# GpSimd issues the stores and raw loads of the second MLP's operands; the first pass spreads its stores

**Trace summary.** One profiled execution on the slowest core, in us unless ns is written; L12 is line 12 of the kernel. 1 busy time (PEld: TensorE's weight loads), 2 busy tenths in 40 slices (PEclk: granted clock), 3 DMA queues, 4 the chain that ended last, 5 costly groups with the idle time before them and its releaser, 6 DMA issues.

```text
span 1673.5 us, 28982 instructions
## 1 busy us (share of the span) xinstructions
PE 1606.4 (96%) x11028; PEld 1573.9 (94%) x11028; DVE 1103.4 (66%) x1603; ACT 783.9 (47%) x1257; POOL 438.3 (26%) x582
## 2 busy tenths in 40 slices
PE   6999988999999999999999999999999999999999
PEld 5999887899989989998999999999999999999999
DVE  5444655576586659466645868679579588588585
ACT  2222333344344435344423556466475575575563
POOL 7867865203550453146135000000000000000000
PEclk9999999999999999999999999999999999999999
DMA  7799799889989998998899888778778788778685
GB/s 197 247 305 300 263 342 336 299 286 340 343 311 305 351 334 293 321 348 294 305 365 329 295 297 284 247 294 289 257 284 281 249 303 282 262 295 276 235 289 170
DMA packets 152330, 489.50 MB, mean 292 GB/s; under 512 B 18048, under 2 KB 67712, under 8 KB 123136
## 3 DMA queue, kind: packets, MB, share of 16 engines
q1 hardware_dynamic: 134368, 457.76, 78.7%
q10 hardware_dynamic: 17824, 29.89, 5.6%
HBM read 406.32 MB, written 81.26 MB: 291 GB/s over the span
## 4 chain that ended last, share of the span: by engine, by line
PE 57%; DMA 21%; POOL 9%; issue 4%; DVE 3%; SPq 0%; ACT 0%; POOLq 0%; DVEq 0%; ACTq 0%
PE banks L823 10%; PE banks L824 10%; PE banks L825 10%; PE banks L801 9%; PE banks L802 9%; PE banks L803 8%; DMA ring<-w_in_split 5%; DMA w_in_split<-prep_b 4%; DMA w_out_split<-prep_a 3%; POOL raw L589 3%; DMA w_in_split<-prep_a 2%; DMA out_dram<-y 2%; POOL prep_early L598 2%; DMA w_out_split<-prep_b 1%; POOL prep_early L596 1%
## 5 line engine op out<-in xcount | busy, mean ns | idle before, releaser
L801 PE MATMUL banks<-combo_hi,ring 128*128 128x384 f32 x1512 | 517.4, 342 | 40.0 <-DMA ring<-w_in_split 30.9
L803 PE MATMUL banks<-combo_hi,ring 128*128 128x384 f32 x1512 | 508.8, 336 | 0.0
L802 PE MATMUL banks<-combo_lo,ring 128*128 128x384 f32 x1512 | 508.6, 336 | 0.0
L823 PE MATMUL banks<-split_hi,ring 128*128 128x384 f32 x1092 | 366.5, 336 | 7.9 <-DVE split_lo L1524 3.6
L825 PE MATMUL banks<-split_hi,ring 128*128 128x384 f32 x1092 | 365.0, 334 | 0.0
L824 PE MATMUL banks<-split_lo,ring 128*128 128x384 f32 x1092 | 364.9, 334 | 0.0
L801 PEld LDWEIGHTS banks<-combo_hi,ring 128*128 128x128 f32 x1512 | 286.2, 189 | 48.5 <-DMA ring<-w_in_split 35.5
L1057 ACT ACTIVATE chain<-banks 128x384 f32<-128x384 f32 x324 | 156.7, 488 | 302.1 <-PE banks L803 300.8
L802 PEld LDWEIGHTS banks<-combo_lo,ring 128*128 128x128 f32 x1512 | 286.5, 190 | 0.0
L803 PEld LDWEIGHTS banks<-combo_hi,ring 128*128 128x128 f32 x1512 | 286.3, 189 | 0.0
L1524 DVE TENSOR_TENSOR split_lo<-g,split_hi 128x768 fp32r<-128x768 f32 x234 | 230.4, 989 | 38.5 <-ACT split_hi L1134 36.6
(11 more groups left out here) (121 smaller groups left out, 2020.4 us busy)
## 6 DMA issues: line engine op xcount, KB each, us to landing
ring<-w_out_split SPq DMA_DIRECT2D x119, 1024.0 KB, 6.4
ring<-w_in_split SPq DMA_DIRECT2D x108, 1024.0 KB, 6.8
ring<-w_in_split SPq DMA_DIRECT2D x108, 768.0 KB, 6.9
ring<-w_out_split SPq DMA_DIRECT2D x35, 512.0 KB, 4.9
raw<-pieces_dram SPq DMA_DIRECT2D x136, 128.0 KB, 5.3
tile_in<-q_k_dram ACTq DMA_DIRECT2D x44, 384.0 KB, 6.3
w_in_split<-weights SPq DMA_DIRECT2D x36, 256.0 KB, 3.7
w_in_split<-prep_early SPq DMA_DIRECT2D x36, 256.0 KB, 3.7
```

Of the source, the lines that this page charges most:

```text
L801: pe.matmul(ps, w_lo, hi, start=first and k == 0, stop=False, skip_group_check=more)
L802: pe.matmul(ps, w_hi, lo, start=False, stop=False, skip_group_check=more)
L803: last = pe.matmul(ps, w_hi, hi, start=False, stop=k == 1, skip_group_check=more)
L823: pe.matmul(ps[:, j, :], w_lo, hi, start=first and k == 0, stop=False, skip_group_check=more)
```

**Old kernel.**

- median of 3 runs: 1677.22 us (1673.49 to 1678.72)
- the profiled execution: 1675.34 us, its span 1673.5 us
- TensorE (PE) matmul busy: 1606.4 us, 96%
- VectorE (DVE), ScalarE (ACT), GpSimd (POOL) busy: 66%, 47%, 26%
- DMA: 489.5 MB, mean 292 GB/s
- granted clock of TensorE, mean: 0.995

**Computes.**

```python
# attention in chunks of 64 keys, per batch (8), head (8), sequence 576, head size 64
scores = q_c @ k_c.T / sqrt(64);  attn = softmax(scores);  x = attn @ v_c      # x: 4608 x 512
# first MLP, d_ff 1536
x = (sigmoid(x @ w_gate) * (x @ w_val)) @ w_out
# second MLP, d_ff 2048: g(h) = h if h >= 1, 0 if h <= -1, else (h + 1)^2 / 4
out = g(x @ w_in) @ w_out2
```

**Patch.** The 112 operands of the second MLP are stored by GpSimd, each right after its split, and the raw loads of their pieces are issued by GpSimd too, with semaphores of their own (`raw2_loaded`). SP no longer stores anything after pass 0 for the preparation. In pass 0 SP's remaining 26 stores follow the ring loads at one each, two where n is divisible by 8, instead of two and one in turn.

```diff
+        raw2_loaded = [sem(f"raw2_loaded{b}") for b in range(4)]
...
             def store_prepared(at):
                 piece, i = made_of(at)
-                more = piece + 1 < PIECES
+                more = piece + 1 < PIECES_1
...
                     if p == 0 and prepared < MADE_1:
-                        many = min(2 if n % 3 else 1, MADE_1 - prepared)
-                    elif 0 < p < MLP1 - 1 and 5 <= n < 29:
-                        many = 1 if n % 4 else 2
-                    elif p == MLP1 - 1 and 6 <= n < 28:
-                        many = 1
-                    else:
-                        many = 0
-                    for _ in range(many):
-                        store_prepared(prepared)
-                        prepared += 1
+                        for _ in range(1 if n % 8 else 2):
+                            store_prepared(prepared)
+                            prepared += 1
...
+            def load_raw(piece, b):
+                pool.dma_start(raw[:, b, :], pieces[piece, b, :, :]).then_inc(raw2_loaded[b], DMA)
+
             def prepare(piece):
...
-                        pool.wait_ge(raw_loaded[b], DMA * (piece + 1))
+                        if first:
+                            pool.wait_ge(raw_loaded[b], DMA * (piece + 1))
+                        else:
+                            pool.wait_ge(raw2_loaded[b], DMA * (piece + 1 - PIECES_1))
...
                     pool.tensor_copy(hi.bitcast(F32R), src).then_inc(prep_hi_ready, 1)
+                    if not first and piece + 1 < PIECES and i in (6, 4):
+                        load_raw(piece + 1, {6: 0, 4: 3}[i])
                     pool.wait_ge(prep_hi_ready, at + 1)
                     pool.tensor_tensor(lo.bitcast(F32R), src, hi, op=ALU.subtract).then_inc(prep_split, 1)
+                    if not first:
+                        pool.wait_ge(prep_split, at + 1)
+                        if piece + 1 < PIECES and i in (7, 4):
+                            load_raw(piece + 1, {7: 1, 4: 2}[i])
+                        pool.dma_start(operand_place(piece, i).rearrange("p l n -> p (l n)"), buf).then_inc(done, DMA)
...
                 if piece == PIECES_1:
...
+                    pool.wait_ge(prep_split, MADE_1)
+                    for b in (0, 1, 2, 3):
+                        load_raw(piece, b)
```

**Outcome.** The kernel now needs 1.0% less time.

The changed kernel takes 1659.46 us in the median of 4 runs (1656.23 to 1663.89), the kernel before 1677.53: a ratio of 0.990, 95% interval 0.987 to 0.993. Measured again beside two other kernels it came out at 0.991 (0.989 to 0.993). The forecast was 1662 and "faster".

The account below looks back on a forecast made before the run. TensorE, busy 96%, was taken to idle on ring loads late because SP and POOL brake each other, and on full DMA in 220 to 310 us. -11 + 2 - 6.5 - 1.5 + 1.5 = -15.5: 1659.8, at the median 1662; range 1642 to 1692.

Parts of the forecast that it names:

- Pass 0's stretch, -11: 220 to 310 us: 8 fewer stores and raw loads by load 20 save 9.1 us of idle time, clock 2.
- The late store, +2: Pass 0, unit 11: ScalarE's third split waits for the 26th store, behind load 27; 0 to 5 us, taken as +2.
- Load 28's wait: Pass 0: ring load 28 waits for the same last store; nothing, up to 3 us if the store is slow.
- Passes 1 to 4, -6.5 and -1.5 of clock: First MLP, passes 1 to 4: 18.5 us of excess idle become 12; half of 3 us of clock in passes 1 and 2.
- POOL's pace, 3.9 us: POOL's time per second-MLP operand, set by store landing with two buffers; 112 operands take 437 us, ending at 755.
- Beside POOL in pass 0's output stage, +1.5: Pass 0's output stage: VectorE's split_lo is slower beside POOL's new work; costs 1.5 us (0 to 3).
- (a): Rival: only pass 0 gains; passes 1 to 4 keep their 18.5 us because DMA throughput binds; 1670 us, chance 0.14.
- (b): Rival: POOL too fast, below 3.2 us per operand, crowds ring loads between 318 and 620 us; 1696 us, chance 0.12.
- (c): Rival: POOL too slow, from 5.6 us per operand; second MLP's first ring load waits; 1763 or 2184 us, chance 0.09.
- (d): Rival: all stalls go in pass 0's stretch and passes 1 to 4; 1640 us, chance 0.10.

Follow-up runs that it names:

- the run with 142 loads: Kernel before, SP issuing all: pass 0's stores spread, its last four through prep_a and prep_b, the 112 even over 142 ring loads from pass 1; 0.985, repeated 0.984.
- The two runs with SP's spread pass 0: Kernel before with only pass 0's 26 stores spread (0.996), and the run with 142 loads, whose last four pass 0 operands use prep_a and prep_b (0.985).
- POOL's queue only: Kernel before with POOL issuing the second MLP's stores and raw loads, pass 0 keeping its old order of stores; ratio 0.996.
- The runs with 152 and 142 loads: SP issues all, pass 0 spread, last four in prep_a and prep_b; 112 stores even over 152 ring loads (from pass 0's load 28) or 142; both 0.985 of kernel before.
- the pair at the same places: The run with 142 loads, repeated, and the same store places issued by POOL; SP 1647.9 us, POOL 1656.3 us.
- the run with POOL even over 142 loads: As the run with 142 loads, but POOL issues the 112 stores, each held to the same place; 0.989 of the kernel before.

**Why the prediction was right, and where its steps were not.**

The number (1662 for 1659.5), the sign and the range held. The mechanism held in part, and the number is closer than the steps are. The steps, by the profiled executions:

- **Pass 0's stretch, -11.** Right in size: its idle time fell by 13.3 us, and where nothing took it back (the run with 142 loads) pass 0 ended 10.5 us earlier (8.9 in its repeat). The 2 us taken from the clock did not come: it was granted at 0.96 there before and after. The rate I took as the DMA's limit, 346 GB/s, was none: the stretch ran at 364 with TensorE losing 2.7 us.
- **The late store, +2.** Found as a step, but its size was wrong: ScalarE waited 10.1 us, TensorE 6.9, and 320 to 330 us ran at a clock of 0.51. The two runs with SP's spread pass 0 end it at 371.3 with the wait and 363.8 without: 7.5 us, of which 5.8 are idle time after 310 us. The term that failed is "the 26th store follows load 27, which goes out at unit 11's product 5". Load 27 stood behind stores that waited for POOL (7.5 us in three waits of SP from 312 to 330 us), and the store behind it went out 7 us after ScalarE was ready. I had priced the landing (5.2 to 10 us; it took 2.8), not the issue. Load 28's wait, put at nothing up to 3 us, shows beside 4.3 us of idle TensorE once the other is gone.
- **Passes 1 to 4, -6.5 and -1.5 of clock.** Measured -11.6: 9.3 of idle time and 2.3 of clock. The step that failed is what was to be left: 12 us of ring waits, because the DMA would be full while POOL's bytes ran beside the ring. The ring waits went entirely, at a DMA share of 0.94 and 0.95 in passes 1 and 2 where "near 1.00" was forecast; in their place stand split_lo (7.3 us instead of 3.6) and the v loads (5.2 us), which the sum had not named for these passes. The sum has a slip too: from its 13 us it takes the usual idle time of 1.0 once, for a stretch of two and a half passes. That the ring loads were late behind SP's waits for POOL may still be so; that it takes POOL's own queue to end it is not borne out. The changed kernel's stores are also spread evenly; the same spread in SP's queue removes nearly all of the ring waits and is faster, and at the same places POOL's queue is the slower one.
- **POOL's pace, 3.9 us.** It was 4.5. An issue costs 0.56 us, not 0.9, plus 0.30 for the wait on its own subtraction, which I had put at 0.1 and as free; stores land in 6.3 us, not 5.4, and casts and subtractions took 0.57 and 0.93. (0.57 + 0.93 + 0.30 + 0.56 + 6.3)/2 = 4.3: the landing rules, as forecast, though not always: 71 of the 112 casts waited for one, 142 us in all. The end at 824 instead of 755 was still ahead of the second MLP's first ring load, so it cost nothing.
- **Beside POOL in pass 0's output stage, +1.5.** No run isolates it. In the kernel before TensorE waited for nothing from 310 us to the end of the pass. With POOL beside it and no late store (POOL's queue only) it waited 5.1 us for split_lo; in the changed kernel 0.8 us beside the long wait. The runs with 152 and 142 loads differ in this too, but TensorE idles 2.7, 2.6 and (repeated) 2.8 us there, so their ends at 366.7, 363.8 and 365.4 us say nothing on it.

The Trainium skill's fit in "DMA: Bandwidth & Descriptors", section "Anatomy of one DMA", gave 2.6 us for a 256 KB store from GpSimd. Here the trace doesn't agree: 6.3 us in the median and 2.3 at the least, in passes where 331 to 339 GB/s were moved in all.

Of the rivals, (a) is refuted: the same bytes over the same engines left no ring waits in passes 1 to 4 of the changed kernel, and 3.8 us of 13.9 when SP alone spread them. By the rule of the Trainium skill in "DMA: Bandwidth & Descriptors", section "Issuing engines are not separate DMA queues", only the sequencer's issue time is saved by another issuer. The trace agrees so far as the pair at the same places goes: from POOL it was 1656.3 us, from SP 1647.9. What the runs add is that the order of the transfers counts, whoever issues them. (b) and (c) had no place at 4.5 us per operand. The all-stalls-gone case (d), at 1640, was reached to within 8 us only by the version with SP.

The errors offset each other: 6 us too much gain in pass 0, 3.6 us too little in passes 1 to 4, and a median that stands 4.4 us below the profiled run where I had put it 1.9 above. That the forecast came within 2.5 us of the median is in part luck.

**What to carry to other kernels.**

If a queue carries both loads that the bound engine needs and stores that wait for another engine, look at how close together those stores stand before moving them to another queue: an even order in the same queue took passes 1 to 3 from 458.7 to 444.1 us, another issuer, whose stores also came out evenly, to 449.2. When an experiment is to hold the places of transfers fixed, count them in the trace: a wait can hold a store back, not bring it forward. When a store is moved later, follow every wait on its landing, on all engines, and ask when it is issued, not only how long it takes to land. After such a wait is taken away, look for the next one on the same semaphore.

**What the runs showed of the hardware that I had not expected.**

A DMA issued by GpSimd held it for 0.56 us in the median (0.54 to 0.69), as against medians of 0.32 to 0.45 us in SP's queue. Its 256 KB stores landed no later for coming from GpSimd: with the stores at the same even places the median of passes 1 to 3 was 6.7 us from either, and 5.5 in the kernel before. DMA sustained 364 GB/s over 90 us, and 377 in the same stretch of the run with POOL even over 142 loads. A single idle of 6.9 us of TensorE stood beside 10 us at a granted clock of 0.51, the lower of its two levels (1.2 of 2.4 GHz). Where the same stretch had no such idle (SP, even over 142 loads), it was granted in full.
